# The closing barrier of a fused attention and two-MoE program: semaphores alone, without GpSimd's drain

## The edit

The block is opened with `no_gpsimd_drain=True`.

```diff
-        block = ctx.enter_context(nc.Block())
+
+        block = ctx.enter_context(nc.Block(no_gpsimd_drain=True))
```

## The program it belongs to

```python
scores = np.where((rel >= 0) & (rel < 64), scale * q @ k.T, -1e9)
x = softmax(scores) @ v                              # to rows: 2304 x 512
x = (1 / (1 + np.exp(-(x @ w_gate))) * (x @ w_val)) @ w_out   # 512 -> 1536 -> 512
logits = x @ r_gate + np.log1p(np.exp(x @ r_noise)) * noise
# each token: its two best of 8 experts, weights by a softmax over the two
for e in range(8):
    for k in range(2):
        h = np.maximum(x[mask] @ w1[e], 0.0)         # 512 -> 1024
        out[mask] += top2_w[mask, k, None] * (h @ w2[e])
```

## The kernel as it stood

| | |
|---|---|
| time, median of three | 987.17 us (986.95 to 987.26) |
| profiled execution: its own time | 986.92 us |
| its span, first to last instruction | 985.1 us |
| TensorE matmul busy | 968.7 us (98%) |
| GpSimd busy | 400.1 us (41%) |
| granted TensorE clock, mean | 0.998 |

### One profiled run, no edit

The page is one execution under the profiler, slowest core; times in us unless marked ns, Lnnn a source line. Parts: engine busy times, 40 slices in busy tenths (PEclk is TensorE's granted clock), DMA queues, the critical chain, the costliest instruction groups (busy, mean ns, idle before and its releaser), DMA issues.

```text
span 985.1 us, 17645 instructions
## 1 busy us (share of the span) xinstructions
PE 968.7 (98%) x6505; PEld 852.2 (87%) x6505; DVE 511.0 (52%) x1277; ACT 368.9 (37%) x892; POOL 400.1 (41%) x401
## 2 busy tenths in 40 slices
PE   8999999999999999999999999999999999999996
PEld 7998887888888888888999899898998989898994
DVE  5665566765756566664554535444434434443510
ACT  6553343433333343323344423343424334333420
POOL 4782224242332434232212414564828283654302
PEclk9999999999999999999999999999999999999999
DMA  7656333243434324232034343772736465573403
GB/s 240 208 175 173 116 118 96 90 137 95 140 108 129 97 74 141 76 97 86 23 118 129 52 132 63 178 164 76 155 80 150 98 156 121 126 151 90 81 12 43
DMA packets 82727, 113.09 MB, mean 115 GB/s; under 512 B 19216, under 2 KB 45840, under 8 KB 82640
## 3 DMA queue, kind: packets, MB, share of 16 engines
q1 hardware_dynamic: 69008, 84.63, 29.2%
q0 software_dynamic: 13344, 27.05, 13.8%
q10 hardware_dynamic: 288, 0.26, 0.1%
HBM read 83.13 MB, written 28.77 MB: 114 GB/s over the span
## 4 chain that ended last, share of the span: by engine, by line
PE 93%; DVE 3%; ACT 1%; issue 1%; DMA 0%; POOLq 0%; SPq 0%; DVEq 0%; ACTq 0%
PE bank L1108 22%; PE bank L1092 21%; PE bank L985 15%; PE bank L1008 14%; PE bank L991 10%; PE bank L989 5%; PE bank L965 2%; PE bank L907 2%; DMA arena<-q 0%; PE bank L1076 0%; DVE arena L1577 0%; DVE arena L1572 0%; DVE xr L1559 0%; PE bank L1034 0%; PE bank L1043 0%
## 5 line engine op out<-in xcount | busy, mean ns | idle before, releaser
L985 PE MATMUL bank<-xr,wr 128*128 128x512 f32 x672 | 240.6, 398 | 2.7 <-DVE arena L1572 2.7
L991 PE MATMUL bank<-xr,wr 128*128 128x256 f32 x864 | 242.6, 281 | 0.0
L1092 PE MATMUL bank<-wr 128*128 128x256 f32 (+1 forms) x1536 | 223.8, 306 | 0.6 <-DVE wr L1716 0.4
L1092 PEld LDWEIGHTS bank<-wr 128*128 128x128 f32 x1536 | 221.3, 190 | 2.1 <-DVE wr L1716 0.7
L770 POOL DMA_INDIRECT arena<-x_rows,shared x120 | 130.8, 1090 | 143.5 <-DVE v_nat L1703 95.3
L738 POOL TENSOR_TENSOR hr<-arena,hr 128x256 fp32r<-128x256 f32 x84 | 61.9, 737 | 267.8 <-ACT hr L1301 267.8
L1008 PE MATMUL bank<-wr,hr 128*128 128x512 f32 x648 | 170.4, 398 | 0.0
L991 PEld LDWEIGHTS bank<-xr,wr 128*128 128x128 f32 x864 | 163.6, 189 | 3.2
L985 PEld LDWEIGHTS bank<-xr,wr 128*128 128x128 f32 x672 | 126.2, 188 | 35.2 <-DVE arena L1572 5.3
L1008 PEld LDWEIGHTS bank<-wr,hr 128*128 128x128 f32 x648 | 114.0, 188 | 23.1 <-issue 0.2
L1108 PE MATMUL bank<-wr 128*128 128x512 f32 (+1 forms) x576 | 133.2, 391 | 0.0
(11 more groups left out here) (158 smaller groups left out, 1018.6 us busy)
## 6 DMA issues: line engine op xcount, KB each, us to landing
arena<-moe_w SPq DMA_DIRECT2D x40, 512.0 KB, 4.3
arena<-moe_w SPq DMA_DIRECT2D x96, 128.0 KB, 5.3
p_rows<-arena SPq DMA_DIRECT2D x28, 256.0 KB, 2.0
v_nat<-p_rows SPq DMA_DIRECT2D x112, 64.0 KB, 2.0
arena<-gv SPq DMA_DIRECT2D x12, 512.0 KB, 4.0
out<-zeros POOLq DMA_DIRECT2D x20, 256.0 KB, 2.7
x_rows<-arena SPq DMA_DIRECT2D x9, 512.0 KB, 3.8
arena<-k SPq DMA_DIRECT2D x17, 256.0 KB, 4.7
```

Of the source, the lines that this page charges most:

```text
L985: pe.matmul(ps_g[m].rearrange("p (a n) -> p a n", a=2), gv_w[:, f, m, kk], xr[:, g % 2, :, kk], start=(kk == 0), stop=False, skip_group_ch ...
L991: mm = pe.matmul(ps_g[m][:, 0:GT], gv_w[:, f, 2 + m, kk], xr[:, g % 2, 0, kk], start=False, stop=(kk == KC - 1), skip_group_check=True)
L1092: mm = pe.matmul(ps_h[u % 2][:, 0:n], w1_r[e % 2][:, a, kk, f * P:(f + 1) * P], xT[p][:, b, kk, 0:n], start=(kk + x == 0), stop=(kk == KC ...
```

## Timing with the edit

Run time stayed within half a per cent, down by 0.22%.

The time went from 987.14 us to 984.94 us, median of 14 runs each (986.61 to 987.47, and 984.63 to 985.53). The ratio is 0.9978, 95% interval 0.9971 to 0.9986. The gain of 2.20 us is 0.22%, just past the bound of 0.2% at which the forecast counts a kernel as faster. The interval of the gain, 0.14% to 0.29%, has that bound inside it; zero lies outside it.

A forecast was written before the change was run, and what follows sets the result against it. TensorE bounds almost all of the span; the end is set by the last engine at the closing barrier, GpSimd in its drain. 987.17 - 2.3 + 0.1 = 984.97, say 984.95 us, range 984.4 to 987.2 us.

The forecast's parts named there:

- gate: At the closing barrier: the last arrival moves from GpSimd's drain end (984.51 us) to SyncE's report (982.17 us), 2.3 us earlier.
- exchange of semaphores: At the closing barrier: 0.1 us allowed for another exchange; the two semaphore steps behind the gate, some 0.5 us, stay.
- the transfer stays on the path: Last scatter at the kernel's end: its transfer still counts, for SyncE waits for it by semaphore until 981.9 us.
- a rest that waits for nothing the data needs: End of GpSimd's closing drain: the scatter landed about 2.3 us before the drain returns; the data needs nothing after that.
- The strongest way to the other side: Behind the span: GpSimd's leftover work must finish there, so the 2.3 us only move past the barrier; time stays 987.1 us.

## Review

### Why the prediction was right, and what it had not seen

The forecast was 984.95 us, by a gate that moves from the end of GpSimd's drain to SyncE's report, 2.3 us, with 0.1 us given back in another exchange of semaphores. Measured were 984.94 us after 987.14 us, ratio 0.9978 (0.9971 to 0.9986). The gate and its price were right; that the two numbers are 0.01 us apart is in part luck, as the last two terms show.

**The main cause: GpSimd's drain ended 2.3 us later than SyncE's report that the last scatter had landed.** In the kernel before, the drain stood from 977.17 to 984.51 us, and SyncE, which waits for the last scatter by its semaphore, had reported to the barrier at 982.2 us. Without the drain the barrier opens with SyncE: with two small DMAs put into SyncE's stream, which held its report back 3.6 us, the changed kernel took 988.75 us, 3.8 us more. With the drain alone written back into the changed kernel the time was 986.95 us, ratio to before 1.0001 (0.9991 to 1.0011). So the drain is what the gain came from, and the other form of the barrier gave nothing that shows, within an interval of about 1 us.

**That the transfer stays on the path: right.** The last scatter is issued at 977.2 us and seen as landed at 981.9 us before the change, and from 977.6 to 982.4 us after it. SyncE's report behind that wait now opens the barrier. The gain is therefore not the 7.3 us of the drain but only the part that stood out behind the report. The prediction called the 2.3 us the time since the landing; they are the time since SyncE's report (982.2 us), and since the landing that SyncE saw it was 2.6 us. The sum used the report, which is the right one of the two. The gate then moved by 2.2 us, counted from the last eviction, as the landing took some 0.1 us longer in the execution after.

**What the drain does in its 7.3 us: the picture behind the sum was incomplete.** The prediction took the last 2.3 us as a rest that waits for nothing the data needs. That holds, but it gave no reason for them. Before the runs I took them for something that follows the landing, and expected a drain of about 2.5 us once the data had landed. With GpSimd made to wait for the landing first, the drain alone took 5.84 us and the kernel 990.7 us. In the kernel before, the scatter's instruction ends at 978.76 us and the drain 5.75 us behind it: behind the scatter's instruction the drain takes some 5.8 us by itself, beside the transfer and not after it. So what stood out can be written as the end of GpSimd's last DMA instruction plus the drain's own work, less the moment of SyncE's report. With the 5.84 us measured apart from the transfer this is 978.76 + 5.84 - 982.17 = 2.4 us, an estimate, against the 2.3 us read from the trace. The 5.84 us are this program's; another has to be measured.

**The drain's work is for what was issued since the last drain.** A second drain right behind the first took 0.05 us. One more drain placed where GpSimd had 31 us of idle time, ahead of the last five scatters, cost nothing there (the idle time was 31.18 against 31.12 us), had 5.4 us of work of its own, and let the final drain return 0.2 us behind the landing. That kernel took 984.68 us, ratio 0.9976 (0.9966 to 0.9985), with its closing drain in place. What the work is proportional to (DMAs, descriptors, something capped) was not measured; there are these points only: nothing issued since, 0.05 us; the program up to its last five scatters, 5.4 us; the whole program, 5.8 us; five scatters, at most 3.5 us (from 979.0 us, the end of the last scatter's instruction, to 982.5 us). How much of the 3.5 us is work and how much a wait for the landing, seen at 982.3 us, is open.

**The exchange of semaphores, 0.1 us longer: the net was right, the parts were not.** Counted from the last instruction that the gate releases, the exchange became 0.3 us shorter (0.57 us before, 0.3 us after), and the time behind the span 0.4 us longer (1.8 us before, 2.2 us after). The prediction had the exchange 0.1 us longer and nothing changed behind the span. Two terms of opposite sign left the 0.1 us that it had allowed, which is luck; what moved both is told in the next part.

**The strongest way to the other side, that the 2.3 us are paid behind the span: mostly ruled out.** The time behind the span grew by 0.4 us and not by 2.3 us. With the barrier of the changed kernel held back 3.6 us it was still 2.1 us. With the work cleared early and no drain at the end it was 1.8 us, but from SyncE's report to the end of the execution it was 2.4 us there and 2.5 us for the change alone, and the whole time was 984.75 us, close to 984.94 us. A payment of about 0.1 us for uncleared work is not excluded. Across all executions the time behind the span goes with a pause of about 0.4 us in GpSimd's queue. Where the profile shows it ahead of GpSimd's last semaphore instruction (before the change, with the drain put back, with the waits before the drain, with two drains, and in both kernels with the early drain) 1.65 to 1.9 us follow the span. Where none lies there (the change alone, and the change with SyncE later) 2.1 to 2.3 us follow. The first six kernels have 562 to 564 recorded instructions of GpSimd, and the pause stands ahead of the 562nd in each, whether that is a semaphore instruction or a drain; the other two have 561. So the plain reading is that the change, which takes one instruction out, put the pause behind the span. No run moved it by itself, say by one more instruction in the changed kernel that is no drain.

The Trainium skill, in VectorE: DVE Perf Modes, section The DRAIN you can't avoid, describes the boilerplate drains that the runtime puts before and behind a kernel as about 12 ns on all five engines. The drains here carry the line of the block and are the program's own. Three of them have that size, VectorE's, ScalarE's and SyncE's (17, 8 and 7 ns); TensorE's took 2980 ns, from 972.8 us, when its last matmuls still ran (the last ends at 975.74 us), and GpSimd's 7344 ns. The rows of the kernel before:

```profile
L96 DVEq DRAIN  x1: 17/17/17, 950.0 to 950.0; - x1
L96 PEldq DRAIN  x1: 2980/2980/2980, 972.8 to 972.8; - x1
L96 ACTq DRAIN  x1: 8/8/8, 976.7 to 976.7; - x1
```

So a closing drain isn't to be passed over by its name.

### What to carry to other kernels

Where GpSimd issues DMAs through the program, look at the queue's rows of the closing barrier, not only at busy time: if GpSimd's drain ends behind the engine that waits for the last store by its semaphore, the difference is about what a barrier without that drain can give (here 2.3 us of the 7.3 us, and 2.20 us were measured). I would use the option only where such a wait exists for every DMA of GpSimd whose data matters at the end; no run here leaves the wait out. If the drain has to stay, a drain placed in an idle stretch of GpSimd shortly before the end gave the same gain here.

### What the runs showed of the hardware that I had not expected

- A drain of GpSimd that began after the last scatter had landed took 5.84 us after the program's DMAs (230 instructions that issue DMAs on GpSimd in this kernel: 120 + 10 + 36 + 40 indirect and 24 direct), and 0.05 us right behind another drain.
- It doesn't wait in line with the transfer: the part behind the scatter's instruction was 5.75 us with the scatter in flight and 5.84 us with it landed.
- GpSimd's queue pauses some 0.4 us at one place near the end of its stream: between its two barrier semaphores (984.6 and 985.0 us before, 984.7 and 985.1 us with the drain put back), but between a branch at 982.5 us and the drain at 983.0 us where a wait and a branch had been put ahead of the drain. In all six kernels that show it, it stands ahead of GpSimd's 562nd recorded instruction, so its place goes with the count of instructions and not with their kind.
- In each of these six the next packet of the profile's instruction queue q14 (8 KB) starts 1.0 to 1.1 us after the pause begins (985.68 us in the kernel before, where the pause begins at 984.58 us). In the changed kernel, which has 561 instructions, that packet starts at 983.96 us, 1.1 us after GpSimd's last instruction ends; with SyncE later it is 1.4 us. That fits a pause at the same count behind the span. Why GpSimd pauses was not tested.
